# Masking and row minimum of negated scores in one VectorE pass per head, with a new order in the step

## The edit

The mask matmuls on TensorE are dropped. VectorE makes, for each head, one pass that adds the mask to the scores, multiplies by -1/8, writes the result to the buffer of the exponents in SBUF and accumulates its row minimum. ScalarE takes the exponent in place, with scale -1 and the minimum as bias. TensorE may write the next scores once the pass is done, no longer once the exponents are. On VectorE the normalisation of an earlier tile stands ahead of the scores' pass in a step; on TensorE most spreads stand directly behind the scores. The constants of the token mixing are waited for after the 11th step of the first batch, not the 3rd, and the loads of U stand ahead of the load of the strided V. TensorE waits for the mask and identity tables directly.

```diff
--- before.py
+++ after.py
@@ -163,17 +163,14 @@
         v3raw = att2.take("v3raw", [3 * RANK, SEQ], f32)
         probs = att2.take("probs", [P, 4, HG * LKEYS], f32)
         probs_t = att2.take("probs_t", [P, 2, HG * P], f32)
-        mask_raw = att2.take("mask_raw", [P, 3, P], f32)
-        mask = att2.take("mask", [P, 3, 2, P], bf16)
-        eye_b = att2.take("eye_b", [P, P], bf16)
+        masks_sb = att2.take("masks_sb", [P, 3, P], f32)
         xn = [att2.take("xn_loc", [P, NL, HG, DH], f32), att2.take("xn_str", [P, NS, HG, DH], f32)]
         v3 = att2.take("v3", [3 * RANK, SEQ], f32r)
         xt = [att2.take("xt_loc", [P, 2, SEQ], f32), att2.take("xt_str", [P, 2, SEQ], f32)]
         mix = att2.take("mix", [3 * RANK, 2 * P], f32r)
-        rmax = att2.take("rmax", [P, 2, HG], f32)
+        low = att2.take("low", [P, 4, HG], f32)
         rsum = att2.take("rsum", [P, 2, HG], f32)
         rinv = att2.take("rinv", [P, 2, HG], f32)
-        nmax = att2.take("nmax", [P, 2, HG], f32)
         warm = att2.take("warm", [P, 512], bf16)
 
 
@@ -212,7 +209,7 @@
         s_first, s_warm = sem("s_first"), sem("s_warm")
         s_qk = [[sem(f"s_qk_{name}{i}") for i in range(2)] for name in ("loc", "str")]
         s_v = [[sem(f"s_v_{name}{i}") for i in range(2)] for name in ("loc", "str")]
-        s_scores, s_rowmax, s_nmax, s_probs = sem("s_scores"), sem("s_rowmax"), sem("s_nmax"), sem("s_probs")
+        s_scores, s_masked, s_probs = sem("s_scores"), sem("s_masked"), sem("s_probs")
         s_pt, s_pt_sb, s_o, s_norm, s_xn = sem("s_pt"), sem("s_pt_sb"), sem("s_o"), sem("s_norm"), sem("s_xn")
         s_xt, s_xt_sb = sem("s_xt"), sem("s_xt_sb")
         s_g, s_gh, s_mix, s_h, s_u = sem("s_g"), sem("s_gh"), sem("s_mix"), sem("s_h"), sem("s_u")
@@ -369,11 +366,11 @@
             load_first()
             load_v(0, 0)
             load_qk(0, 1)
+            sp.dma_start(ux[0][0:TT], u_loc).then_inc(s_const2, 16)
+            sp.dma_start(ux[1][:], u_str).then_inc(s_const2, 16)
             load_v(0, 1)
             for g in range(3):
                 sp.dma_start(v3raw[RANK * g:RANK * g + RANK, :], v_mix).then_inc(s_const2, 16)
-            sp.dma_start(ux[0][0:TT], u_loc).then_inc(s_const2, 16)
-            sp.dma_start(ux[1][:], u_str).then_inc(s_const2, 16)
             for b in range(1, BATCH):
                 for h in range(2):
                     load_qk(b, h)
@@ -491,13 +488,10 @@
             def exponents(n, b):
 
                 g, r, k = NQ * b + n, rows_of(n), keys_of(n)
-                act.wait_ge(s_nmax, g + 1)
-                if g >= 4:
-                    act.wait_ge(s_pt, g - 3)
+                act.wait_ge(s_masked, g + 1)
                 for i in range(HG):
-                    ins = nc.scalar.activation(probs[0:r, g % 4, k * i:k * i + k],
-                                               pair_bank[g % 2][0:r, i // 2, k * (i % 2):k * (i % 2) + k],
-                                               ACT.Exp, bias=nmax[0:r, g % 2, i:i + 1], scale=SCALE)
+                    p = probs[0:r, g % 4, k * i:k * i + k]
+                    ins = nc.scalar.activation(p, p, ACT.Exp, bias=low[0:r, g % 4, i:i + 1], scale=-1.0)
                 ins.then_inc(s_probs, 1)
 
             def act_step(n, b, cur, prev):
@@ -639,7 +633,7 @@
                         take_un(b, 2 * (o - 13))
                         take_un(b, 2 * (o - 13) + 1)
 
-            nc.scalar.dma_start(mask_raw[:], masks).then_inc(s_const, 16)
+            nc.scalar.dma_start(masks_sb[:], masks).then_inc(s_const, 16)
             nc.scalar.dma_start(ident[:], eye).then_inc(s_const, 16)
             for b in range(BATCH):
                 for n in range(NQ):
@@ -686,16 +680,11 @@
                 for i in range(2):
                     nc.vector.memset(vx[h][i][:, :, :, DH:VC], 1.0).then_inc(s_prep, 1)
             dve.wait_ge(s_const, 32)
-            for kind in range(3):
-                nc.vector.tensor_copy(mask[:, kind, :, :],
-                                      mask_raw[:, kind, :].unsqueeze(1).to_broadcast([P, 2, P])
-                                      ).then_inc(s_prep, 1)
-            nc.vector.tensor_copy(eye_b[:], ident[:]).then_inc(s_prep, 1)
 
             def mix_constants():
                 dve.wait_ge(s_const2, 80)
                 nc.vector.tensor_copy(v3[:], v3raw[:]).then_inc(s_prep, 1)
-                dve.wait_ge(s_prep, 9)
+                dve.wait_ge(s_prep, 5)
                 lo = slice(RANK, 2 * RANK)
                 nc.vector.tensor_tensor(v3[lo, :], v3raw[lo, :], v3[lo, :].bitcast(f32),
                                         ALU.subtract).then_inc(s_prep, 1)
@@ -729,22 +718,20 @@
                                         rinv[0:r, g % 2, :].unsqueeze(2).to_broadcast([r, HG, DH]),
                                         ALU.mult).then_inc(s_xn, 1)
 
-            def row_max(n, b):
+            def mask_scores(n, b):
 
                 g, r, k = NQ * b + n, rows_of(n), keys_of(n)
-                s = pair_bank[g % 2][0:r, :, 0:2 * k].rearrange("p a (h k) -> p a h k", h=2)
+                kind = 2 if n >= NL else int(n > 0)
                 dve.wait_ge(s_scores, g + 1)
-                nc.vector.reduce_max(rmax[0:r, g % 2, :].rearrange("p (a h) -> p a h", a=2), s,
-                                     axis=AX.X).then_inc(s_rowmax, 1)
-
-            def shift(n, b):
-
-                g, r = NQ * b + n, rows_of(n)
-                dve.wait_ge(s_rowmax, g + 1)
-                if g >= 2:
-                    dve.wait_ge(s_probs, g - 1)
-                nc.vector.tensor_scalar(nmax[0:r, g % 2, :], rmax[0:r, g % 2, :], -SCALE, None,
-                                        ALU.mult).then_inc(s_nmax, 1)
+                if g >= 4:
+                    dve.wait_ge(s_pt, g - 3)
+                for i in range(HG):
+                    c = k * (i % 2)
+                    ins = nc.vector.tensor_tensor_reduce(
+                        out=probs[0:r, g % 4, k * i:k * i + k], in0=pair_bank[g % 2][0:r, i // 2, c:c + k],
+                        in1=masks_sb[0:r, kind, 0:k], scale=-SCALE, scalar=3.0e38, op0=ALU.add, op1=ALU.min,
+                        accum_out=low[0:r, g % 4, i:i + 1])
+                ins.then_inc(s_masked, 1)
 
             def mix_split(mb, h):
 
@@ -773,18 +760,14 @@
             def dve_step(n, b, cur, prev):
 
                 done = (n - 4, b) if n >= 4 and cur else ((n - 4 + NQ, b - 1) if n < 4 and prev else None)
+                if done:
+                    row_sums(*done)
+                    inverses(*done)
+                    norm(*done)
                 if prev and n in (0, 5):
                     mix_split(b - 1, n // 5)
-                if done:
-                    row_sums(*done)
                 if cur:
-                    row_max(n, b)
-                if done:
-                    inverses(*done)
-                if cur:
-                    shift(n, b)
-                if done:
-                    norm(*done)
+                    mask_scores(n, b)
                 if prev and n < 4:
                     add_u(b - 1, n)
                 if prev and 5 <= n < 9:
@@ -793,7 +776,7 @@
             for b in range(BATCH):
                 for n in range(NQ):
                     dve_step(n, b, True, b > 0)
-                    if b == 0 and n == 2:
+                    if b == 0 and n == NQ - 1:
                         mix_constants()
 
 
@@ -1040,22 +1023,17 @@
                 g, r, k, h = NQ * b + n, rows_of(n), keys_of(n), int(n >= NL)
                 dst = pair_bank[g % 2]
                 if g >= 2:
-                    pe.wait_ge(s_probs, g - 1)
+                    pe.wait_ge(s_masked, g - 1)
                 if g == 0:
                     pe.wait_ge(s_first, 32)
                 elif g == 2 or n == NL or (n == 0 and b):
                     pe.wait_ge(s_qk[h][b % 2], 32 * (b // 2 + 1))
-                if h:
-                    kind, q0, k0 = 2, SROWS * (n - NL), SROWS * (n - NL)
-                else:
-                    kind, q0, k0 = int(n > 0), TT * n, TT * n
-                for a in range(2):
-                    mm(dst[0:r, a, 0:2 * k], eye_b[:, 0:r], mask[:, kind, :, 0:k], start=True, stop=False)
+                q0 = k0 = SROWS * (n - NL) if h else TT * n
                 for slot in range(2):
                     for a in range(2):
                         rows = slice(DH * a, DH * a + DH)
                         ins = mm(dst[0:r, a, k * slot:k * slot + k], q_sb[h][b % 2][rows, slot, q0:q0 + r],
-                                 k_sb[h][b % 2][rows, slot, k0:k0 + k], start=False, stop=(slot == 1))
+                                 k_sb[h][b % 2][rows, slot, k0:k0 + k], start=True, stop=True)
                 ins.then_inc(s_scores, 1)
 
             def probs_turned(m, mb):
@@ -1114,7 +1092,7 @@
                 if i % CT == 0:
                     pe.wait_ge(s_mix, 2 * mb + c // 2 + 1)
                     if mb == 0 and i == 0:
```

(15 more changed lines are left out.)

## The program it belongs to

```python
scores = scale * np.matmul(q, k.transpose(0, 1, 3, 2))          # scale = 1 / 8
mask_local = (rel >= 0) & (rel < stride)                         # heads 0 to 3, stride = 32
mask_strided = (rel >= 0) & (pos[None, :] % stride == pos[:, None] % stride)   # heads 4 to 7
scores = np.where(masks[None, :, :, :], scores, -1000000000.0)
scores = scores - np.max(scores, axis=-1, keepdims=True)
attn = np.exp(scores)
attn = attn / (np.sum(attn, axis=-1, keepdims=True) + 1e-09)
return np.matmul(attn, v)
...
xt = x.transpose(0, 2, 1)
h = xt @ U @ V
u = x + h.transpose(0, 2, 1)
```

## Where the time went without the edit

| what | before |
|---|---|
| median of 3 runs | 1081.46 us |
| lowest, highest | 1080.73, 1083.02 us |
| the profiled execution's own time | 1080.81 us |
| its span | 1079.0 us |
| TensorE matmul busy (PE) | 1019.2 us, 94% |
| VectorE busy (DVE) | 414.3 us, 38% |
| ScalarE busy (ACT) | 302.5 us, 28% |
| mean granted TensorE clock | 0.974 |

### Profiler output for the unedited kernel

The page is one execution under the profiler, slowest core; times in us unless marked ns, Lnnn a source line. Parts: engine busy times, 40 slices in busy tenths (PEclk is TensorE's granted clock), DMA queues, the critical chain, the costliest instruction groups (busy, mean ns, idle before and its releaser), DMA issues. The chain is left out here.

```text
span 1079.0 us, 14596 instructions
## 1 busy us (share of the span) xinstructions
PE 1019.2 (94%) x5736; PEld 907.0 (84%) x5736; DVE 414.3 (38%) x944; ACT 302.5 (28%) x724; POOL 69.6 (6%) x96
## 2 busy tenths in 40 slices
PE   5977777899999999999999989999999999999998
PEld 3756665789999999999999979989999999998997
DVE  2244444542222143335464782645422442212221
ACT  2355554331122233222132251321311321111110
POOL 0000000000000000003131230422000000000000
PEclk8599999799999999999999999999999999999999
DMA  9533200211111255204333462233213531022200
GB/s 251 145 82 105 65 1 1 69 48 74 74 74 47 66 173 170 88 23 110 103 118 127 149 205 71 88 133 118 92 55 127 166 128 59 30 88 88 88 30 30
DMA packets 67222, 101.42 MB, mean 94 GB/s; under 512 B 27185, under 2 KB 34737, under 8 KB 67154
## 3 DMA queue, kind: packets, MB, share of 16 engines
q1 hardware_dynamic: 63666, 90.77, 26.1%
q0 software_dynamic: 3200, 9.45, 3.0%
q10 hardware_dynamic: 288, 0.26, 0.1%
HBM read 67.43 MB, written 33.03 MB: 93 GB/s over the span
## 5 line engine op out<-in xcount | busy, mean ns | idle before, releaser
L810 DVE SCALAR_TENSOR_TENSOR hl<-pair_bank,hh 128x384 fp32r<-128x384 f32 x192 | 106.9, 557 | 519.2 <-ACT hh L545 519.2
L545 ACT ACTIVATE hh<-pair_bank 128x384 fp32r<-128x384 f32 x192 | 94.3, 491 | 629.6 <-PE pair_bank L1170 629.5
L1168 PE MATMUL pair_bank<-uh,w1h 128*128 128x384 f32 x768 | 260.3, 339 | 1.4 <-DVE ul L805 1.4
L1170 PE MATMUL pair_bank<-uh,w1l 128*128 128x384 f32 x768 | 259.5, 338 | 0.0
L1169 PE MATMUL pair_bank<-ul,w1h 128*128 128x384 f32 x768 | 258.5, 337 | 0.0
L1168 PEld LDWEIGHTS pair_bank<-uh,w1h 128*128 128x128 f32 x768 | 145.0, 189 | 8.8 <-DVE ul L805 1.7
L1186 PE MATMUL pair_bank<-w2h,hl 128*128 128x512 f32 x384 | 152.2, 396 | 0.0
L1184 PE MATMUL pair_bank<-w2h,hh 128*128 128x512 f32 x384 | 151.6, 395 | 0.0
L1185 PE MATMUL pair_bank<-w2l,hh 128*128 128x512 f32 x384 | 151.4, 394 | 0.0
L1169 PEld LDWEIGHTS pair_bank<-ul,w1h 128*128 128x128 f32 x768 | 144.7, 188 | 6.8
L1170 PEld LDWEIGHTS pair_bank<-uh,w1l 128*128 128x128 f32 x768 | 144.5, 188 | 0.0
(11 more groups left out here) (114 smaller groups left out, 1042.0 us busy)
## 6 DMA issues: line engine op xcount, KB each, us to landing
wraw<-w SPq DMA_DIRECT2D x64, 256.0 KB, 3.2
half<-res SPq DMA_DIRECT2D x36, 256.0 KB, 2.1
res<-half SPq DMA_DIRECT2D x12, 768.0 KB, 5.8
u_in<-un_t SPq DMA_DIRECT2D x12, 768.0 KB, 5.3
u_t<-acts SPq DMA_DIRECT2D x4, 1152.0 KB, 5.1
u_in<-u_t SPq DMA_DIRECT2D x6, 768.0 KB, 5.7
mixed<-res SPq DMA_DIRECT2D x18, 256.0 KB, 2.4
x<-mixed POOLq DMA_DIRECT2D x24, 192.0 KB, 5.8
```

The source lines that it names most:

```text
L545: nc.scalar.activation(hh[:, s % 2, :], hid_bank[s % 2][:, 0:GT], ACT.Relu).then_inc(s_hh, 1)
L810: nc.vector.scalar_tensor_tensor(hl[:, s % 2, :], hid_bank[s % 2][:, 0:GT], 0.0, hh[:, s % 2, :].bitcast(f32), ALU.max, ALU.subtract).then ...
L1168: mm(dst, w1h[:, f, c, :], uh[i][:, c, :], start=(c == 0), stop=False)
L1170: ins = mm(dst, w1l[:, f, c, :], uh[i][:, c, :], start=False, stop=(c == CT - 1))
```

## A guess before measuring

The attention's gain was to reach the end almost whole, with VectorE limiting its steps at 2.9 us. Start 10, slow clock 10 and steps 18 make 38 us, less 2 for loads: 1081.5 - 36 = 1045.5 us, range 1030 to 1061.

## Measured

The kernel now needs 7.2% less time.

| what | before | after |
|---|---|---|
| median | 1082.24 us (4 runs) | 1004.62 us (4 runs) |
| the profiled execution's own time | 1080.81 us | 1003.1 us |
| its span | 1079.0 us | 1001.3 us |
| mean granted TensorE clock | 0.974 | 0.997 |

The ratio is 0.9279, 95% interval 0.926 to 0.9298: the change takes 78 us off, twice the 36 us that were forecast, and 1004.6 us lies far under the range of 1030 to 1061 us. One run of the changed kernel took 1021.35 us at a mean clock of 0.976; it is not among those that the ratio compares.

A forecast was written before the change was run, and what follows sets the result against it.

The forecast's parts named there:

- the stages behind the attention: Matmul stages after the first 200 us: untouched, TensorE kept full, so the attention's gain or loss reaches the end almost whole.
- the stretch without work at the start: Start of the attention: VectorE waits 9.67 us for a constant, TensorE 10.21 us behind it; removing this gains 10 us.
- the slow clock behind that stretch: After the start: clock at 0.50, some 30 us where 20 would do; another 10 us gained if the clock stays up.
- the weighted sum waits 0.93 us in the loop: Each steady step: weighted sum waits for normalisation, behind row maximum and this step's scores; normalisation first opens this loop.
- TensorE alone would need 2.1 us a step: Steady steps: 3.46 us less the 0.93 us wait and 0.45 us of mask matmuls leaves 2.1 us for TensorE.
- VectorE becomes the limit: Steady steps: VectorE, not TensorE, sets the new step, through its passes, normalisation and residual sum.
- The 0.45 us for the mask matmuls: Steady steps: dropping the mask matmuls frees some 0.45 us of TensorE in each step.
- the step is then 2.9 us: Steady steps: four passes 1.5 us, normalisation 0.8 and residual sum 0.6 make 2.9 us, 0.55 us less.
- the four passes: VectorE's step: 0.29 us a pass, or 0.44 with a separate minimum readout; four take 1.2 to 1.8 us, say 1.5.
- the 33 steps of the last three batches: Last three batches: 0.55 us less per step over 33 steps, 18 us gained.
- The way to the other side: Steady steps: pass costs 0.8 us instead of 0.37, step 4.6 us, time about 1100 us; chance of slower 0.04.
- 2 us had been taken off for loads: Start: 2 us deducted from the 38 us gain because the start still waits for loads.

## Afterwards

### Why the prediction was right in its direction and wrong in its size

The main cause of the measured outcome is VectorE's order in a step. The kernel before normalised an earlier tile behind the row maximum of this step's scores, and TensorE's weighted sum could not go on before that normalisation: scores, row maximum, normalisation, weighted sum, next scores formed one loop of 3.46 us. With the normalisation put ahead of the row maximum, and nothing else changed, the kernel went to 0.9533 (0.9478 to 0.9589) of its time, some 50 of the 78 us; its second and third batch took 32.5 us each in place of 43.0, at a clock of 1.00 in both kernels. With that order alone taken back out of the changed kernel it took 1112.3 us, more than before the change, though a slow clock has a part in that time: at a clock of 1.00 its step was 3.33 us, where the changed kernel takes 2.2 us. The rest, by runs with one part changed: the later wait for the constants of the token mixing, with the loads of U ahead, gave a ratio of 0.9855 alone; putting the constants back in the changed kernel cost 33 us (1037.2 against 1004.6 us); the place of the spreads (the matmuls that spread the low-rank result of the token mixing, moved to directly behind the scores) is worth 0.9363 - 0.9279, some 9 us; and the fused pass of mask and row minimum, with the mask matmuls that it removes, 0.9361 - 0.9279, some 9 us too. Since these parts meet in one loop, they do not add up.

Point by point:

- Forecast: the stages behind the attention are not touched, so what it gains goes to the end almost whole. Right: they took 875.2 us before and 872.9 us after.
- Forecast: the stretch without work at the start, 10 us, goes, as the constants of the token mixing are waited for later. Right. The weighted sums there follow each other in 1.9 us, and the granted clock stays at 1.00 through all four batches, up to 120.9 us.
- Forecast: the slow clock behind that stretch costs another 10 us. The size was too small for this kernel. With the constants alone the first batch went from 51.4 to 32.5 us, as forecast for both together; but in the changed kernel the constants' part is worth 33 us, and in the profiled execution 22.2 of 25.6 us of that are in the first batch: with the constants waited for early TensorE idled 9.9 us, and the clock was then 0.50 up to 54.3 us even though TensorE was busy from 24 us on. The weighted sums of the first batch followed each other in 3.2 to 3.7 us, where they take 1.9 to 2.0 us without this.
- Forecast: the weighted sum waits 0.93 us in the loop, and the new order opens it. Right, and it is the main cause, as above.
- Forecast: TensorE alone would need 2.1 us a step, and VectorE becomes the limit. Only in part. In the fourth batch VectorE goes through several steps without a gap (from 89.4 to 97.7 us and from 102.3 to 110.7 us), but over a stretch of 29.0 us, a batch long, TensorE is busy for 28.75 us and VectorE for 22.6 us. So TensorE is at least as much the limit, and the two weighted sums that were 3.46 us apart are 2.17 us apart, near the 2.1 us named for TensorE. The 0.45 us for the mask matmuls was itself too much: with them and both orders changed TensorE is busy for 30.8 us in a batch of 11 steps, without them for 28.6 us, 0.2 us a step.
- Forecast: the step is then 2.9 us, VectorE's time for one step, 0.55 us less than before. This is the step that failed. The step of 3.46 us went to 2.17 us, 1.3 us less, and the mean over the 11 steps of a batch fell as much, from 3.91 to 2.63 us. In a step that VectorE fills without a gap, 2.06 us long, the normalisation took 0.84 us against 0.8 forecast, but the four passes took 0.85 us and not 1.5, and the residual sum 0.37 us and not 0.6. The forecast added durations of single instructions and gave the readout of the minimum a place of its own. On VectorE the next instruction starts before the one ahead has ended: passes of 0.28 us start every 0.21 us, and the readout hides behind the next pass. The trace of the kernel before showed it: an instruction for the sums that lasts 0.16 us was followed 0.08 us after its start by the row maximum.

```profile
121.65 0.16 DVE L712 TENSOR_SCALAR rsum<-bank 96x4 f32<-96x4 f32 x1
121.73 0.68 DVE L737 TENSOR_REDUCE rmax<-pair_bank 96x4 f32<-96x512 f32 x1
```

- Forecast: the 33 steps of the last three batches gain, 18 us in all. The batches behind the first gained 14.1 us each, 42.4 us. The count left out two things as well: the 11 steps of the first batch get the new pace too (32.5 us with the constants alone, 23.5 us with all), and the tail with its five steps went from 16.8 to 12.6 us, part of the 18.3 us gained in the last stretch. How much of that is the pace is not shown, as the clock was 0.50 for 13.3 of the 16.8 us before and for 6.8 of the 12.6 us after.
- The way to the other side (a pass with its minimum costs 0.8 us, 33 steps lose 38 us, the first batch gives back most of its 20 us, and the time is about 1100 us) did not come: the pass costs 0.21 us. Its sum was also wrong: 1081.5 + 38 - 20 is 1099.5 us only if the first batch keeps its 20 us; if it gives back most of them, the sum is well over 1100 us.

In sum: 20 us were forecast for the first batch and 27.9 came; 18 us for the others and 42.4 came; nothing for the tail, and 4.2 came; 0.9 us at the very start, where 2 us had been taken off for loads, and 2.3 us in the stages behind make up the rest of the 77.7 us of span.

What stays open is why the clock fell in the kernel that has the pass but VectorE's old order, where TensorE was never idle for more than 2.3 us at a time: its first three batches took 44.0, 50.7 and 58.6 us, at clocks of 0.60, 0.74 and 0.59, though its step at a clock of 1.00 was 3.33 us, shorter than the 3.46 us of the kernel before, which kept its clock through its second and third batch. So its 1112.3 us are the loop and a slow clock together, and what either is worth there is not separated; the loop itself is seen in the 0.99 us of waiting in a step.

### What to carry to other kernels

When an engine works in a fixed order, look at each operation that another engine waits for, and ask what stands ahead of it and is itself waiting: work that is ready (here the normalisation of an older tile) belongs ahead of work that waits for this step's result. Price a chain of short VectorE instructions from start to start, by neighbours in the timeline, not by their durations. Count every stage that the new pace reaches, the first batch and the tail included, and price an idle stretch of TensorE with the slow clock behind it at the pace of the new kernel, not the old: here the same wait cost about 15 us in the kernel before and 33 us in the changed one.

### What the runs showed of the hardware that was not expected

- A slow clock can stay on a busy TensorE. In the changed kernel with the constants' wait put back, TensorE idled 9.9 us, then ran at 0.50 from 24 to 54.3 us, though it was busy for all of that time. With VectorE's order alone changed the clock came back at 39.2 us, after unbroken work from 25 us on.
- The clock can also fall without a long idle stretch. In the kernel before with the later wait for the constants alone, the same pattern of steps, with 32.6 us of work in each batch of 43.0 us, kept a clock of 1.00 through two batches and fell to 0.50 in the next, at 148.4 us, with no gap over 1.5 us in front of it.
- VectorE's pass with a minimum over 128 columns out of PSUM lasts 0.28 us, and the next starts 0.21 us after it; the readout of 0.08 us costs nothing that shows.
- ScalarE's exponent in place, out of SBUF, is a little dearer than the one out of PSUM was: 386 ns against 361 ns a head, and four of them took 1.28 us against 1.13 us. It did not bound anything here.
